# Other leads in the plan of orders: the second batch's weighing and the third batch's turns

### What does this kernel compute?

```python
def _attn_ref(q, k, v):                       # B, H, S, D = 4, 8, 576, 64
    q_d, k_d, v_d = (t.reshape(B, H, Sd, 4, D).mean(axis=3) for t in (q, k, v))
    out_up = np.repeat(sm_attn(q_d, k_d, v_d), 4, axis=2)
    mask = np.abs(pos[:, None] - pos[None, :]) < 4
    attn = softmax(np.where(mask, scale * q @ k.T, -1e9))
    return out_up + attn @ v
x = attn_out as (2304 tokens, 512)
h = x @ w_in;  r = np.maximum(h, 0.0);  x = (s * (r * r) + b) @ w_out     # 512 -> 2048 -> 512
h = x @ w_in2; out = (h - np.tanh(h)) @ w_out2
```

### What was edited?

Two `lead`s in the plan are larger: that of `turn_probs` in the third batch (b == 2) goes from 3 to 5, and that of `weigh` in the second batch (b == 1) from 1 to 3.5. Costs, ranks, dependencies and the instructions themselves are the same; the orders come out of the simulation of the plan anew.

```diff
@@ -420,7 +420,7 @@
                     after += [("weigh", b, i - 2)] if i > 1 else []
                 else:
                     after.append(("weigh", b, i - 1) if i else ("weigh", b - 1, steps(b - 1) - 1))
-                o.add("PE", 0.25 if b else 0.2 * n, (0, b, rank + 1 + kh), ("turn_probs", b, i, kh), after, lead(b, behind), fills=True)
+                o.add("PE", 0.25 if b else 0.2 * n, (0, b, rank + 1 + kh), ("turn_probs", b, i, kh), after, lead(b, behind) + (2 if b == 2 else 0), fills=True)
@@ -429,7 +429,7 @@
                 after.append(("add_up", b * NSUB - 1, NPART - 1))
             elif b:
                 after += [("late_add", FOURS - 1, 0), ("late_add", FOURS - 1, 1)]
-            o.add("PE", 0.7 if b else 0.2 + 0.15 * n, (0, b, rank + 2 * turned_in(b)), ("weigh", b, i), after, lead(b, behind), fills=True)
+            o.add("PE", 0.7 if b else 0.2 + 0.15 * n, (0, b, rank + 2 * turned_in(b)), ("weigh", b, i), after, lead(b, behind) + (2.5 if b == 1 else 0), fills=True)
```

### What did one profiled run look like?

How to read it: one execution, slowest core, us unless ns; L and a number is a source line. 1 busy time by engine, 2 the same in 40 slices (tenths; PEclk the granted TensorE clock), 3 DMA queues, 4 the chain that set the end, 5 groups by cost and what they waited for, 6 DMA issues and landing times.

```text
span 875.0 us, 15930 instructions
## 1 busy us (share of the span) xinstructions
PE 856.9 (98%) x6028; PEld 808.0 (92%) x6028; DVE 584.4 (67%) x794; ACT 438.3 (50%) x1052; POOL 385.3 (44%) x375
## 2 busy tenths in 40 slices
PE   7899989999999999999999999999999999999998
PEld 6899989999989999999999989988889998998996
DVE  8762988899989999983214477768644348444444
ACT  4686745644655455445656444446533236333332
POOL 4787979866797463534732100104211316112120
PEclk9899999999999999999999999999999999999999
DMA  9971243221432211002102240101501010310013
GB/s 231 316 260 42 76 157 128 82 79 73 155 111 96 71 60 56 34 1 100 38 28 97 85 148 25 49 25 49 169 25 49 25 48 28 95 49 25 25 49 72
DMA packets 34253, 72.80 MB, mean 83 GB/s; under 512 B 3617, under 2 KB 14497, under 8 KB 34177
## 3 DMA queue, kind: packets, MB, share of 16 engines
q1 hardware_dynamic: 32480, 69.95, 25.0%
q10 hardware_dynamic: 1696, 1.84, 0.8%
HBM read 62.34 MB, written 9.44 MB: 82 GB/s over the span
## 4 chain that ended last, share of the span: by engine, by line
PE 88%; POOL 6%; DVE 2%; issue 2%; DMA 1%; ACT 1%; POOLq 0%; ACTq 0%
PE acc L2179 21%; PE hid L2151 20%; PE hid L2216 19%; PE acc L2233 14%; PE pa L2233 7%; POOL gl L1268 2%; POOL own L1230 2%; PE acc L1983 2%; DMA own<-in_vc_dram 1%; PE pa L2112 1%; DVE x2l L1639 1%; PE pa L2080 1%; PE pa L2093 1%; PE pa L2123 1%; POOL vd L1236 1%
## 5 line engine op out<-in xcount | busy, mean ns | idle before, releaser
L1268 POOL TENSOR_TENSOR gl<-relu,gh 128x288 fp32r<-128x288 f32 x128 | 144.4, 1131 | 140.6 <-PE acc L2179 100.9
L2179 PE MATMUL acc<-gh,wbh 128*128 128x288 f32 (+1 forms) x512 | 154.2, 301 | 0.0
L2151 PE MATMUL hid<-xh,wah 128*128 128x288 f32 x512 | 153.5, 301 | 0.0
L2179 PE MATMUL acc<-gl,wbh 128*128 128x288 f32 (+1 forms) x512 | 151.8, 296 | 0.0
L2151 PE MATMUL hid<-xh,wal 128*128 128x288 f32 x512 | 151.6, 297 | 0.0
L2179 PE MATMUL acc<-gh,wbl 128*128 128x288 f32 (+1 forms) x512 | 151.5, 296 | 0.0
L2151 PE MATMUL hid<-xl,wah 128*128 128x288 f32 x484 | 143.1, 297 | 0.0
L1865 ACT ACTIVATE relu<-hid 128x288 f32<-128x288 f32 x128 | 52.4, 410 | 146.1 <-PE hid L2151 117.9
L2216 PE MATMUL hid<-x2h,wqh 128*128 128x384 f32 x336 | 113.2, 337 | 2.5 <-DVE odd L1675 2.5
L2216 PE MATMUL hid<-x2h,wql 128*128 128x384 f32 x336 | 113.2, 337 | 0.0
L2216 PE MATMUL hid<-x2l,wqh 128*128 128x384 f32 x336 | 112.8, 336 | 0.0
(11 more groups left out here) (200 smaller groups left out, 1776.4 us busy)
## 6 DMA issues: line engine op xcount, KB each, us to landing
w2b_raw<-in_w2b_dram SPq DMA_DIRECT2D x24, 512.0 KB, 3.2
kl<-in_kw_dram SPq DMA_DIRECT2D x6, 960.0 KB, 6.8
vl<-in_vw_dram SPq DMA_DIRECT2D x6, 960.0 KB, 5.4
x2T<-ystage SPq DMA_DIRECT2D x8, 576.0 KB, 3.1
own<-in_vc_dram SPq DMA_DIRECT2D x24, 160.0 KB, 2.3
x2raw<-x2T SPq DMA_DIRECT2D x10, 384.0 KB, 3.7
out_dram<-ostage SPq DMA_DIRECT2D x30, 128.0 KB, 2.4
own<-in_kc_dram SPq DMA_DIRECT2D x12, 288.0 KB, 3.4
```

The costliest lines, as they stand in the source:

```text
L1268: g.tensor_tensor(out=gl[:, turn % LRING1, 0:NS], in0=relu[:, f % 2, :], in1=gh[:, turn % GRING1, 0:NS].bitcast(F32), op=ALU.subtract).the ...
L2151: one = pe.matmul(dst, w[:, f, d, :], x[:, j % XRING, d, :], start=i == 0, stop=i == 3 * KT - 1)
L2179: one = pe.matmul(acc[:, d, n], w[:, f, cols], g[:, turn % ring, n], start=(f == 0 and p == 0), stop=(f == FT - 1 and p == 2))
```

### How fast was the old version?

| | |
|---|---|
| median of 3 runs | 876.29 us (876.11 to 877.95) |
| the profiled execution | 876.78 us, span 875.0 us |
| TensorE matmul busy | 856.9 us, 98% of the span |
| VectorE, ScalarE, GpSimd busy | 584.4, 438.3, 385.3 us |
| chain that ended last | PE 88%, POOL 6%, DVE 2% |

### What happened to the run time?

Change in run time: +0.21%.

The changed kernel took 878.93 us in the median of 20 runs (876.68 to 881.0), against 876.75 us for the kernel before (20 runs, 875.1 to 878.67). The ratio is 1.0021, with a 95% interval of 1.0013 to 1.0029: slower by about 0.2%, where 4.6 us (about 0.5%) less had been forecast. The profiled execution took 878.26 us.

A forecast was written before the change was run, and what follows sets the result against it. TensorE, busy for 98% of the span, was taken as the bound. Of 2.40 + 2.09 + 1.70 = 6.19 us removable (870.1 us), about three quarters, 4.6 us, was counted, giving 871.7 us, range 868.5 to 877.5 us.

The forecast's parts named there:

- 1.6 us for new waits: Held back from the 6.19 us: up to 0.9 us left at the weighing, and moved steps meeting late low halves or full banks.
- 2.40 + 2.09 + 1.70 = 6.19 us: Removable sum: weighing's wait at 127.81 us, turn's wait at 249.49 us, and two slow groups after the weighing.
- a move of single steps by one or two groups: The change adds no instruction and moves the weighing and turn steps one or two groups of 1.6 us further back.
- The weighing would wait no more, and its clock loss would go: Second batch's last weighing, 127.81 us: the 2.40 us wait for GpSimd's group sums and 1.70 us of slow groups are removable.
- three quarters of 4.1 us: Weighing's share, 2.40 us wait plus 1.70 us slow groups, of which about three quarters was counted on.
- work to fill the gap is there: Output groups after the weighing and turn need low halves from about 116.27 us and 246.91 us, before the waits cost.
- The forecast's reason for the quarter: A move by one group leaves up to 0.9 us at the weighing; other moved steps may meet late low halves or full banks.
- The turn at 249.5 us would be moved by its larger lead: A third-batch turn at 249.49 us, held 2.09 us until ScalarE's exponential emptied the bank, would move back and stop waiting.
- The term itself: The 2.09 us wait of TensorE at the turn at 249.49 us, counted as removable.
- The way to the other side: Delays add up over a batch's four steps; two new 3 us waits with slower groups, about 879 us; slower had chance 0.16.

### Why was the prediction wrong?

The forecast was 871.7 us; 878.93 us were measured, and the ratio to before was 1.0021 (1.0013 to 1.0029).

**The main cause.** The weighing's larger lead re-planned the orders of all engines, up to the fourth batch about 130 us later, and there made TensorE wait anew. The changed kernel waits 3.39 us at 257.1 us for a PSUM bank (one of the two that the small steps share) and then runs two groups with 1.50 us more on a lower clock (granted 0.76), while a wait of 2.09 us at 249.5 us is gone: a net of 3.39 + 1.50 - 2.09 = 2.80 us of the 3.81 us that the stretch from 217 to 280 us became longer. Two runs show it. With only the step that waited put two matmul groups back in the changed kernel, where it had stood before the change, that stretch fell from 65.01 to 62.19 us and the ratio to before was 0.9992 (0.998 to 1.0004). With only one low half (the low part of a hidden value, which GpSimd makes) put ahead of the group sums in GpSimd's order, it fell to 61.63 us and the ratio was 0.9976 (0.9966 to 0.9986), 0.45% below the changed kernel (1.0021 - 0.9976). The remaining 1.0 us of the 3.81 is not put down to one place; about half of it are four matmuls at 215.2 us, which a late low half of the tokens held up, so that they took 1.2 us instead of 0.7.

**How the bank came to be late.** From about 240 us to this place GpSimd's order differs from before in one pair: a low half now stands ahead of the group sums that had come before it. So it was these sums that ran while VectorE made a large product, and they took 3.43 us, not 1.06 us; before, the low half had run under the product, for 2.65 us. They were done at 246.65 us, so that the next load into the same buffer was issued at 246.68 us (244.21 us before). GpSimd idled 1.12 us for it, made the next sums (from 250.39 us), and only then the low half (253.59 us). ScalarE's order is fixed too; its next activation waited 3.39 us for that low half, and behind the activation stood the copy that frees the bank (256.66 us). That the low half held the bank up is shown by the run that moved it; that the late load came from the slow sums is read from the trace, and no run tried it.

**The step that failed: 1.6 us for new waits.** The forecast called 2.40 + 2.09 + 1.70 = 6.19 us removable and kept back about 1.6 us of it for what the new order might cost. In the profile all 6.19 us went, but 8.1 us came: 1.06 us in the stretch from 99 to 164 us, 1.17 us in the next, to 217 us, and 5.90 us in the one to 280 us, where the 3.39 and 1.50 us stand. The forecast also took the change for a move of single steps by one or two groups. The weighing moved by four, and many steps of attention behind it got new places against three other engines.

**The weighing would wait no more, and its clock loss would go: right.** The 2.40 us wait and the 1.70 us of slow groups at 128 us are gone.

**This would be worth three quarters of 4.1 us: right there, and by other means than argued.** The stretch from 99.5 to 164 us became 3.04 us shorter. But the argument, that work to fill the gap is there and so the gap is gain, is wrong. With the second batch's last weighing alone moved two groups back in the kernel before, it took 877.5 us beside 877.43 us (ratio 1.0001): TensorE ran up to 4 us ahead and then waited 2.73 us, again with slow groups behind, at the scores (queries times keys) for GpSimd's sums, which were ready only 0.5 us earlier. With these scores moved back too, the ratio was 1.0002. TensorE is 98% busy, yet here the step that reads GpSimd's next sums cannot come much sooner than these sums. The new plan kept its 3.04 us with another order on the other engines as well; which of those moves made it possible was not tried. (The forecast's reason for the quarter has a slip too: one group of 1.6 us leaves 0.8 of the 2.40 us, not 0.9.)

**The turn at 249.5 us would be moved by its larger lead: wrong, misread.** It was taken for a turn of the third batch. It is the first turn of the fourth, which the trace shows: the third batch's four weighings have ended by 236.5 us. The larger lead of the third batch's turns moves nothing at all; with it alone the plan gives the orders of before. And that turn waited for a bank, to which a lead is not added in the plan. The 2.09 us left this turn because the whole order shifted with the weighing's lead, and 3.39 us came at the columns (the transposes of the band's output) behind it.

**The term itself was real.** With this turn's two transposes moved back beside the weighing, the ratio was 0.998 (0.9969 to 0.999), where the weighing alone gave 1.0001: about 1.8 us of the 2.09, uncertain by over 1 us, and 1.43 us in the traces of the two.

**The way to the other side was named, its price met partly by luck.** The forecast gave a chance of 0.16 to a time slower by over 0.2%, and about 879 us as its price: delays add up, the columns come later, and two waits of 3 us come, each with slower groups behind it. The time is met, the way only in part. One such wait came, 3.39 us at a bank with slower groups behind it, beside two of 1.21 and 0.83 us; and the columns that waited stood two groups earlier in TensorE's order than before, not later.

### What carries over to other kernels?

A wait of the busiest engine for a slower helper is worth its length only if the helper's later products are not needed soon after (here 2.40 us went and 2.73 us came): look for the next reader of that engine and ask how early it will be ready. When orders come from a simulated plan, a small lead in one place can re-deal everything behind it: compare the built orders before pricing, since one knob may do nothing and another may do much far away. Where an engine with a fixed order stands between, the step to move can be on an engine that is busy for 44% of the time: one low half ahead of one pair of sums was worth 0.45% here.

### What did the runs show of the hardware?

GpSimd's time for one and the same operation depends on what VectorE does. Two pairs of `apart` sums (group sums) in the kernel after, and the VectorE instruction that ran over most of each:

```profile
243.22 3.43 POOL L1243 TENSOR_TENSOR apart<-own 64x144 f32<-64x144 f32 x2
...
252.45 1.06 POOL L1243 TENSOR_TENSOR apart<-own 64x144 f32<-64x144 f32 x2
```

```profile
243.10 2.02 DVE L1566 TENSOR_TENSOR prod<-vl,prob 128x1792 f32<-128x1792 f32 x1
...
252.88 2.48 DVE L1517 TENSOR_REDUCE sc<-prod 128x35 f32<-128x2240 f32 x1
```

Over a product of two tensors the pair took 3.43 us, over a reduction 1.06 us. In the kernel before, the sums that took 3.43 us here had no such product over them, and took 1.06 us:

```profile
243.12 1.06 POOL L1243 TENSOR_TENSOR apart<-own 64x144 f32<-64x144 f32 x2
```

The low halves (L1268) of the kernel before took 0.79 to 0.82 us in all 25 cases without VectorE work over them. Where one of the two large products (L1508, L1566) covered the most of them they took over 1.5 us, up to 3.16, in 19 of 26 cases; four of the 26 still took 0.80 to 0.81 us. The Trainium skill, "GPSIMD Engine Reference", section 1 (Specifications), says that GpSimd's SBUF interfaces are shared with VectorE, with contention when VectorE has two SBUF inputs; the trace agrees in most cases, by 0.8 us against up to 3.16 us. So a pace by GpSimd is partly one by VectorE, and an order that shifts the two against each other moves it.

Whether TensorE's clock falls behind a wait did not follow the wait's length. It fell to the lower of its two levels, 1.2 GHz, for a time (granted 0.76 in the mean of 7 us) behind waits of 2.40, 2.73, 3.39 and 2.08 us, and stayed at 1.00 behind 2.09, 2.12 and 2.58 us. The same small program stretch shows both: with the weighing alone moved back the clock fell behind 2.73 us, and the stretch from 99 to 164 us took 65.26 us; with two turns moved as well, which lie later, it held behind 2.58 us, and the same stretch took 63.56 us. The Trainium skill, "TensorE: Matmul & The Clock Gate", section "What's actually happening", calls the number of matmuls at the lower clock, at a kernel's start, variable from run to run for the same kernel. No run here tests that at the start, but over a whole execution the runs show such a spread: the mean granted clock of the kernel before was 0.990 to 0.996 in 31 executions of one program.
